# Two homes for a block's raw data, and four token rows computed one unit earlier

## The edit

The alpha rows get a second tile, q a second place (`odd_q`), and k alternates between two slots of `x_mid`. ScalarE no longer issues the loads of blocks 1 to 7: SyncE does, block 1 at the start of the program and block `b + 1` between the loads of unit `b - 2`. From block 3 on, rows 0 to 3 of a block are computed in steps 12 to 15 of the unit before (for the last block, two of them in steps 14 and 15), the others move to earlier steps, and GpSimd's decays follow their rows. Blocks 0 to 2 keep their steps.

```diff
+EARLY = {(-2, 1): (0, 1), (-2, 2): (2,), (-2, 4): (3,), (-2, 5): (4, 5), (-2, 6): (6, 7), (-2, 7): (8,), (-2, 8): (9,),
+         (-2, 9): (10,), (-2, 10): (11,)}
+STEADY = {(-3, 12): (0,), (-3, 13): (1,), (-3, 14): (2,), (-3, 15): (3,), (-2, 1): (4, 5), (-2, 2): (6, 7),
+          (-2, 4): (8,), (-2, 5): (9,), (-2, 7): (10,), (-2, 8): (11,)}
+FINAL = {(-3, 14): (0,), (-3, 15): (1,), (-2, 1): (2,), (-2, 2): (3,), (-2, 4): (4, 5), (-2, 5): (6, 7), (-2, 7): (8,),
+         (-2, 8): (9,), (-2, 9): (10,), (-2, 10): (11,)}
+def rows_at(u, s):
+    return [(b, i) for b in range(UNITS)
+            for i in (EARLY if b < 3 else STEADY if b < UNITS - 1 else FINAL).get((u - b, s), ())]
+def ends_at(u, s):
+    return [u + 2] if u + 2 < UNITS and s == (7 if 3 <= u + 2 < UNITS - 1 else 9) else []
+def keys_at(u, s):
+    return [u + 2] if u + 2 < UNITS and s == (10 if 3 <= u + 2 < UNITS - 1 else 11) else []
...
-        ba = sb("ba", [P, 2, ROWS, D])
+        ba = [sb("ba0", [P, 2, ROWS, D]), sb("ba1", [P, 2, ROWS, D])]
...
+        odd_q = sb("odd_q", [P, 2, ROWS, D])
+        bq = [<x_mid slot 5>, odd_q[:, :, :, :]]
+        bk = [<x_mid slot j> for j in (6, 4, 6, 4, 6, 4, 6, 6)]
...
+            def next_alpha(b):
+                if b >= 2:
+                    sp.wait_ge(s_qt, 3 * (b - 1))
+                    sp.wait_ge(s_kh, 5 * (b - 1))
+                    sp.wait_ge(s_dpad, b - 1)
+                if b < UNITS:
+                    raw(sp, ba[b % 2], alpha, b, s_ra[b % 2])
+            def next_q(b):
+                if b >= 2:
+                    sp.wait_ge(s_qo, 32 * (b - 1))
+                if b < UNITS:
+                    raw(sp, bq[b % 2], q, b, s_rq[b % 2])
+            def next_k(b):
+                done = b - 1 if b < UNITS - 1 else b
+                if done > 0:
+                    sp.wait_ge(s_ko, 32 * done)
+                    sp.wait_ge(s_kend, done)
+                if b < UNITS:
+                    raw(sp, bk[b], k, b, s_rk[b % 2])
...                                                  # SyncE's unit(u):
                     load_kS(n + 1)
                     load_tm(n + 1)
+                    next_q(b + 1)
                     load_kS(n + 2)
                     gap(a)
                     load_S(n + 2)
                     load_v(n + 2)
                     load_tm(n + 2)
+                    if b + 1 < UNITS - 1:
+                        next_k(b + 1)
                     load_kS(n + 3)
                     load_S(n + 3)
                     load_v(n + 3)
                     load_tm(n + 3)
+                    next_alpha(b + 1)
...
                     load_kS(n)
                     load_tm(n)
+                    if b + 1 == UNITS - 1:
+                        next_k(b + 1)
...                                                  # SyncE, before the first unit:
+            next_q(1)
+            next_k(1)
+            next_alpha(1)
...                                                  # ScalarE's loop over the steps:
-                if unit_ok(u + 3):
-                    if s == 12:
-                        next_alpha(u + 3)
-                    if s == 13:
-                        next_q(u + 3)
-                    if s == 14:
-                        next_k(u + 3)
...                                                  # GpSimd's slot(u, s):
+                for b, i in rows_at(u, s):
+                    if i < 3:
+                        decay_keys(b, i + 1)
+                        run_decays(b, i + 1)
+                    if i == 3:
+                        decay_queries(b)
                         whole_blocks(b)
-                    if s == at[8]:
+                    if i == 7:
                         over_second(b)
-                    if s == at[11]:
+                    if i == 11:
                         over_third(b)
```

More of the change, by code:

```diff
@@ L44 @@
 GROUPS = 2 * ROWS // SUB
-def block_slots():
-    return {1: (0, 1), 2: (2,), 4: (3,), 5: (4, 5), 6: (6, 7), 7: (8,), 8: (9,), 9: (10,), 10: (11,)}
+EARLY = {(-2, 1): (0, 1), (-2, 2): (2,), (-2, 4): (3,), (-2, 5): (4, 5), (-2, 6): (6, 7), (-2, 7): (8,), (-2, 8): (9,),
[11 more added lines that the diff above has]
+    return [u + 2] if u + 2 < UNITS and s == (10 if 3 <= u + 2 < UNITS - 1 else 11) else []
 def place(s):
@@ L121, in gated_attention_ffn @@
         mask = sb("mask", [P, 4])
-        bq = x_mid[:, 5].rearrange("p c t -> p (c t)").rearrange("p (h r d) -> p h r d", h=2, r=ROWS)
-        bk = x_mid[:, 6].rearrange("p c t -> p (c t)").rearrange("p (h r d) -> p h r d", h=2, r=ROWS)
+        odd_q = sb("odd_q", [P, 2, ROWS, D])
+        bq = [x_mid[:, 5].rearrange("p c t -> p (c t)").rearrange("p (h r d) -> p h r d", h=2, r=ROWS), odd_q[:, :, :, :]]
+        bk = [x_mid[:, j].rearrange("p c t -> p (c t)").rearrange("p (h r d) -> p h r d", h=2, r=ROWS)
+              for j in (6, 4, 6, 4, 6, 4, 6, 6)]
         x_in = x_mid[:, 7]
         staged = x_mid[:, 0:5].rearrange("p u c t -> p (u c t)")
-        ring = [ba[:, :, :, :].rearrange("p h r d -> p (h r d)")[:, j * DM:(j + 1) * DM] for j in range(3)] + \
+        ring = [ba[0][:, :, :, :].rearrange("p h r d -> p (h r d)")[:, j * DM:(j + 1) * DM] for j in range(3)] + \
                [prod[:, :, :, :].rearrange("p h r d -> p (h r d)")[:, j * DM:(j + 1) * DM] for j in range(3)]
@@ L134, in groups @@
             return t.rearrange("p h (g r) d -> p (h g) r d", r=SUB)
-        bq6, bk6, ba6, prod6 = groups(bq), groups(bk), groups(ba[:, :, :, :]), groups(prod[:, :, :, :])
+        bq6, bk6, ba6 = [groups(x) for x in bq], [groups(x) for x in bk], [groups(x[:, :, :, :]) for x in ba]
+        prod6 = groups(prod[:, :, :, :])
         sS6 = sS[:, :].rearrange("p (g x) -> p g x", g=GROUPS)
@@ L145, in gated_attention_ffn @@
         s_pzero, s_ident, s_i2, s_const, s_dzero = (sem(x) for x in ("s_pzero", "s_ident", "s_i2", "s_const", "s_dzero"))
-        s_rq, s_rk, s_ra = sem("s_rq"), sem("s_rk"), sem("s_ra")
+        s_rq, s_rk, s_ra = ([sem(f"{x}{j}") for j in range(2)] for x in ("s_rq", "s_rk", "s_ra"))
         s_prod, s_red = sem("s_prod"), sem("s_red")
@@ L248, in write_q @@
                 sp.wait_ge(s_qt, 3 * (b + 1))
-                write_rows(bq, d_q, s_qo)
+                write_rows(bq[b % 2], d_q, s_qo)
             def write_k(b):
@@ L254, in write_k @@
                     sp.wait_ge(s_tm, 64 * PAIRS * b)
-                write_rows(bk, d_k, s_ko)
+                write_rows(bk[b], d_k, s_ko)
             def write_e(b):
@@ L370, in store @@
                     sp.dma_start(out[t0:t0 + P, :], stage[c][:, :]).then_inc(s_out[c], 16)
-            raw(sp, bk, k, 0, s_rk)
-            raw(sp, ba, alpha, 0, s_ra, (2, 3))
+            raw(sp, bk[0], k, 0, s_rk[0])
+            raw(sp, ba[0], alpha, 0, s_ra[0], (2, 3))
             sp.wait_ge(s_pzero, 1)
@@ L587, in load_v0 @@
                     act.dma_start(vv[r0:r1, n], src.rearrange("(c t) d -> t c d", t=CHUNK)).then_inc(s_v[n], 16)
[L589 to L602, removed]
             def w_high(j):
@@ L684, in finish @@
                 if u == 5:
[L685 to L688, removed]
+                    act.wait_ge(s_qo, 32 * (UNITS - 1))
+                if u in (4, 6):
+                    act.wait_ge(s_ko, 32 * (u + 2))
+                    act.wait_ge(s_kend, u + 2)
                 for c in range(KM):
@@ L700, in finish @@
                     copy(dst, acc_ps[:, c, 0:U]).then_inc(s_acc_free, 1)
-            raw(act, bq, q, 0, s_rq)
-            raw(act, ba, alpha, 0, s_ra, (0, 1))
+            raw(act, bq[0], q, 0, s_rq[0])
+            raw(act, ba[0], alpha, 0, s_ra[0], (0, 1))
             load_v0(0)
@@ L743, in row @@
                 if i == 0:
-                    dve.wait_ge(s_rq, 64 * (b + 1))
-                    dve.wait_ge(s_rk, 64 * (b + 1))
+                    dve.wait_ge(s_rq[b % 2], 64 * (b // 2 + 1))
+                    dve.wait_ge(s_rk[b % 2], 64 * (b // 2 + 1))
                     if b:
@@ L753, in row @@
                 if i < SUB:
-                    keys, each = bk6[:, :, 0:i + 1, :], bq6[:, :, i:i + 1, :].to_broadcast([P, GROUPS, i + 1, D])
+                    keys, each = bk6[b][:, :, 0:i + 1, :], bq6[b % 2][:, :, i:i + 1, :].to_broadcast([P, GROUPS, i + 1, D])
                     of, sums = prod6[:, :, 0:i + 1, :], sS6[:, :, i:i + ROWS * i + 1:ROWS]
@@ L757, in row @@
                     j = i // SUB * SUB
-                    keys, each = bk[:, :, 0:j, :], bq[:, :, i:i + 1, :].to_broadcast([P, 2, j, D])
+                    keys, each = bk[b][:, :, 0:j, :], bq[b % 2][:, :, i:i + 1, :].to_broadcast([P, 2, j, D])
                     of, sums = prod[:, :, 0:j, :], sSh[:, :, i:i + ROWS * (j - 1) + 1:ROWS]
@@ L785, in key_ends @@
                 by = ebl[:, :, 0:D].rearrange("p h (o d) -> p h o d", o=1).to_broadcast([P, 2, ROWS, D])
-                nc.vector.tensor_tensor(prod[:, :, :, :], bk, by, ALU.mult).then_inc(s_kend, 1)
```

(50 more changed lines are left out.)

## The program it belongs to

```python
state = alpha[:, :, t, :, None] * state + einsum('bhd,bhe->bhde', k[:, :, t], v[:, :, t])   # for t in 768 tokens
y[:, :, t] = einsum('bhd,bhde->bhe', q[:, :, t], state)
x = y.transpose(0, 2, 1, 3).reshape(3072, 384)
h = x @ w_in;   g = where(h >= 1, h, where(h <= -1, 0, (h + 1) ** 2 / 4));   x = g @ w_out
h = x @ w_in2;  out = (h * clip(h + 3, 0, 6) / 6) @ w_out2
```

## Where the time went without the edit

| what | before |
|---|---|
| time, median of 3 | 1086.58 us |
| the profiled execution's own time, and its span | 1088.13 us, 1086.2 us |
| TensorE matmul busy, 0 to 130 us / 130 to 205 / 205 to 279 / 279 to 353 us | 53.5 / 62.4 / 71.9 / 71.3 us |
| granted clock of TensorE in the last three of these stretches | 0.89 / 0.98 / 1.00 |
| share of the 16 DMA engines, 42 to 48 us / 48 to 56 / 116 to 122 / 122 to 130 us | 0.91 / 1.12 / 0.99 / 1.12 |
| VectorE, ScalarE, GpSimd busy over the span | 597.4, 438.4, 261.4 us |

### Its profile

One profiled execution on the slowest core, in us unless ns is written; L12 is line 12 of the kernel. 1 busy time (PEld: TensorE's weight loads), 2 busy tenths in 40 slices (PEclk: granted clock), 3 DMA queues, 4 the chain that ended last, 5 costly groups with the idle time before them and its releaser, 6 DMA issues.

```text
span 1086.2 us, 24095 instructions
## 1 busy us (share of the span) xinstructions
PE 958.4 (88%) x9864; PEld 931.8 (86%) x9864; DVE 597.4 (55%) x1176; ACT 438.4 (40%) x849; POOL 261.4 (24%) x296
## 2 busy tenths in 40 slices
PE   0025669999999999999999999999999999999998
PEld 0025668998989889988899999999999999999998
DVE  6637649688586685875864447533333333333332
ACT  1001425544544445444455455433333333333333
POOL 5233332353332322533320124210101010101000
PEclk9999989999999999999999999999999999999999
DMA  8563762642735426336334314000000000000000
GB/s 188 145 124 64 159 119 43 154 79 63 153 64 137 85 43 164 77 93 117 61 92 73 74 37 131 23 1 23 1 22 23 1 23 1 22 1 23 1 22 22
DMA packets 164909, 74.61 MB, mean 69 GB/s; under 512 B 132864, under 2 KB 150976, under 8 KB 164800
## 3 DMA queue, kind: packets, MB, share of 16 engines
q1 hardware_dynamic: 154576, 57.15, 23.5%
q10 hardware_dynamic: 10224, 15.93, 6.4%
HBM read 51.12 MB, written 20.74 MB: 66 GB/s over the span
## 4 chain that ended last, share of the span: by engine, by line
PE 60%; issue 18%; POOL 8%; DVE 6%; DMA 3%; ACT 3%; ACTq 2%; SPq 0%; POOLq 0%; DVEq 0%
PE h_ps L516 10%; PE acc_ps L516 9%; PE h_ps L518 9%; PE h_ps L517 9%; PE acc_ps L517 9%; PE acc_ps L518 9%; ACTq L238 2%; DVE prod L760 2%; POOL ba L957 2%; POOL x_mid L951 2%; DVE h_ps L885 1%; POOL q L1015 1%; ACT g L669 1%; PE at_ps L458 1%; ACT g L672 1%
## 5 line engine op out<-in xcount | busy, mean ns | idle before, releaser
L885 DVE SCALAR_TENSOR_TENSOR h_ps<-g,h_ps 128x384 f32<-128x384 f32 x256 | 143.4, 560 | 287.6 <-ACT g L674 179.4
L582 ACT ACTIVATE g_hi<-h_ps 128x384 fp32r<-128x384 f32 x256 | 125.5, 490 | 168.9 <-DVE h_ps L885 168.2
L674 ACT ACTIVATE g<-h_ps,half_bias 128x384 f32<-128x384 f32 x128 | 74.5, 582 | 170.6 <-PE h_ps L518 170.6
L516 PE MATMUL acc_ps<-g_hi,wb_hi 128*128 128x384 f32 x384 | 136.5, 356 | 7.2 <-ACT x_mid L582 6.2
L516 PE MATMUL h_ps<-x_hi,wa_hi 128*128 128x384 f32 x384 | 137.3, 357 | 0.0
L518 PE MATMUL h_ps<-x_hi,wa_lo 128*128 128x384 f32 x384 | 133.5, 348 | 0.0
L517 PE MATMUL h_ps<-x_lo,wa_hi 128*128 128x384 f32 x384 | 133.5, 348 | 0.0
L517 PE MATMUL acc_ps<-g_lo,wb_hi 128*128 128x384 f32 x384 | 130.3, 339 | 0.0
L518 PE MATMUL acc_ps<-g_hi,wb_lo 128*128 128x384 f32 x384 | 130.0, 339 | 0.0
L669 ACT ACTIVATE g<-h_ps,half_bias 128x384 f32<-128x384 f32 x128 | 74.6, 582 | 133.5 <-PE h_ps L518 112.0
L517 PE MATMUL acc_ps<-wa_lo,g_hi 128*128 128x384 f32 x384 | 128.3, 334 | 0.0
(11 more groups left out here) (125 smaller groups left out, 1729.2 us busy)
## 6 DMA issues: line engine op xcount, KB each, us to landing
pT<-d_p SPq DMA_DIRECT2D x32, 168.0 KB, 2.9
x_mid<-in_q ACTq DMA_DIRECT2D x32, 144.0 KB, 3.9
d_k<-x_mid SPq DMA_DIRECT2D x16, 288.0 KB, 2.5
d_q<-x_mid SPq DMA_DIRECT2D x16, 288.0 KB, 3.2
d_e<-prod SPq DMA_DIRECT2D x16, 288.0 KB, 3.8
kS<-d_e SPq DMA_DIRECT2D x64, 72.0 KB, 3.1
tm<-d_q SPq DMA_DIRECT2D x64, 72.0 KB, 2.9
tm<-d_k SPq DMA_DIRECT2D x64, 72.0 KB, 2.7
```

The lines of the kernel that those rows point to most:

```text
L516: nc.tensor.matmul(out_ap, hi_l, hi_r, start=start, stop=False, skip_group_check=True)
L582: return nc.scalar.activation(dst, src, ACT.Copy, **kw)
L674: nc.scalar.activation(g[:, s % 2, :], h_ps[:, s % HBANKS, 0:U], ACT.Relu, bias=half_bias[:, 1:2], scale=1.0).then_inc(s_sq, 1)
L885: nc.vector.scalar_tensor_tensor(full, g[:, s % 2, :], ops[0], full, ops[1], ops[2]).then_inc(s_g, 1)
```

## Expected

From about 130 us TensorE bounds the kernel; before that, in the fill, a chain through block stage, DRAM store and load back. 1086.6 less 6 (fill) and 3 (steady units) gave about 1077.5 us, range 1066 to 1087 us.

## Timing with the edit

Run time went up by 1.3%.

The changed kernel takes 1100.95 us against 1086.5 us: 1.0129 times as long (95% interval 1.0094 to 1.0163), slower by about 14 us. The profiled execution took 1102.61 us, its span is 1100.8 us.

What follows compares the result with a forecast made beforehand.

Steps and rivals of the forecast that it cites:

- moving rows to steps 12 to 15 only shifts VectorE work that has room: Steady units: rows of the next block computed in steps 12 to 15 were given no cost in the sum.
- The rival that the prediction gave for a slower kernel: Steady units: SyncE's extra issues and VectorE-GpSimd row hand-overs lose 2 us in six units, fill gains 3; 1093 us; slower: 0.09.
- The fill: Before about 130 us: waits for d_e, tm and kS shrink towards medians without raw loads beside them; 6 us, at most 8.5.
- The allowance for the store of d_p: Fill: 6 us taken instead of at most 8.5, since this strided store stays beside the chain's transfers.
- TensorE's waits for `pT`: Steady units: 9.7 us of waiting for VectorE left unchanged, as the row ahead of that step stays as long.
- The waits for ScalarE's copy out of the accumulators: Steady units: ScalarE loses twelve issues a unit before emptying the accumulators; half of TensorE's 6.2 us taken, 3 us.

## Afterwards

### Why the prediction was wrong

The main cause: rows 0 to 3 of a block were put into steps 12 to 15 of the unit before, but the tile for the sums of scores stayed single. The reduction of row 0 had to wait until the scores of the block before were stored, 35.5 us over five blocks; GpSimd's decays waited for the rows, the third `x_lo` of a unit stood behind them in GpSimd's queue, and TensorE, which bounds the kernel, stood idle for 37.9 us in four units and ran at half its clock for 20 us behind these stops. With rows back at their old steps the kernel took 1051.5 instead of 1101 us, so the early rows cost 49 us; with a second tile for the sums and `x_lo` ahead of the decays it took 1053.6 us with the rows still early.

- The step that failed is "moving rows to steps 12 to 15 only shifts VectorE work that has room". VectorE had the room: with the two edits just named, the early rows cost nothing that can be told. But a row needs more than that: its product goes to `prod`, its sums to `sS`, and it ends in a decay on GpSimd. The change gave q, k and alpha a second home; the wait for the store at row 0, unchanged in the code, showed that the sums had one, and that this store is the last of SyncE's four jobs behind the end of a block. At step 1 of the next unit it was done (in the kernel before, issued by 285.5 us, the row's sums at 292.4); at step 12 it had just begun (271.62 and 271.77 us in the changed kernel).
- The rival that the prediction gave for a slower kernel named the place, VectorE and GpSimd handing rows to each other in short steps, but priced it at 2 us a unit and 1093 us in all. It was 8 to 11 us in four units: the rival counted the length of the hand-over and not the store. The hand-over alone is also real: with the second tile and the old queue order TensorE still waited 3.1 us a unit, and the kernel took 1073.0 us.
- The fill was right in mechanism and small in size. Expected were 6 us, 8.5 at most, as the store of d_e and the loads behind it no longer stand beside raw loads; the first accumulator matmul came 9.2 us earlier (120.7 instead of 129.9 us), and loading blocks 1 and 2 late again, with rows at their old steps, cost 9.9 us (one run). All of it reached the end, as the prediction said: from that matmul on, both kernels need 928.7 us. The allowance for the store of d_p, which stays beside these transfers, was not needed.
- TensorE's waits for `pT`, 9.7 us, were left as they were: wrong, the changed kernel has 0.8 us of them. The prediction saw that a wait for GpSimd goes, but took the VectorE row ahead of `pT` to stay as long. The diff moves one GpSimd function, `over_second`, from row 8's step to row 7's; beside it and the GpSimd product behind it row 8's product took 2.69 us, without them 0.95 us. Putting the function back alone, with rows at their old steps, cost 14.7 us, more than the 11.6 us of waits that came back.
- The waits for ScalarE's copy out of the accumulators, 6.2 us, were taken at half, 3 us; 1.2 us of them are left. Giving ScalarE its loads of blocks 3 to 7 back, with rows at their old steps, cost 6.2 us, with 4.4 us of such waits; the mechanism is right, and half was too little.
- The clock was left out of the sum. A long wait takes time twice: in 205 to 575 us the changed kernel is idle for 31.1 us at a mean granted clock of 0.95, the one with rows at their old steps for 1.7 us at 1.00. By the Trainium skill, "TensorE: Matmul & The Clock Gate", Part 1, a gate passes only half of the clock's pulses to an array that has not been busy; the trace agrees: behind 8 us of idle time the granted clock is 0.50 and the matmuls start 0.32 us apart, at 1.00 they start 0.17 us apart.

Together: the fill some 10 us, `over_second` 15 and ScalarE's queue 6 make 31 of the 33 us that the change gains without early rows, where the prediction summed 9; the early rows cost 49 us, which turns this gain into the 14 us of loss that were measured (the kernel before took 1084.4 us beside these runs and 1086.5 beside the changed kernel). Each term comes from a kernel of its own, so overlaps between them are not resolved, and the steps of the other block work that moved with the rows (`whole_blocks`, one step earlier) were not tried alone.

### What to carry to other kernels

Before work is moved ahead of a block's boundary, list everything it writes, not only what it reads: each tile that still holds the last block's result needs a second home or an earlier store, and the wait that was free at the old place shows which. Then look at what stands behind the moved work in each in-order queue; an operation that the bounding engine needs goes ahead of work that only has to be done some time. A wait can also come from how long an operation takes beside another engine's, so a row's length is not fixed when its neighbour moves. A change that ends slower can hold several gains: here two edits turned 1.3% slower into 2.8% faster.

### What the runs showed of the hardware

- Where a VectorE product of two SBUF operands and a GpSimd product overlapped, one of them kept its time and the other took longer by about the overlap. VectorE paid in row 8's product, 128x768, 2.69 us instead of 0.95 us, once a unit, in the kernel before and again when `over_second` was put back, with GpSimd's two products at their usual 1.00 us; and in the product of the key ends, 128x1152, 2.46 us in the changed kernel (262.79 to 265.25 us) around a GpSimd `x_lo` (263.01 to 264.03 us), where such a product with no GpSimd beside it takes 1.35 us (84.12 us of the kernel before). GpSimd paid at 325.59 us of the kernel with `over_second` put back: its `x_lo`, 0.99 to 1.02 us elsewhere, took 2.16 us beside the key ends' product (325.53 us), which took 1.35 us. By the Trainium skill, "GPSIMD Engine Reference", section 1 (Specifications), GpSimd shares its SBUF interfaces with VectorE, and VectorE instructions with two SBUF inputs contend with it; these durations agree.
- Issuing alone can be long: the eight transfers of d_p, 18 KB each, keep SyncE's queue for 5.32 us (271.62 us of the changed kernel), and the wait behind the last of them is then only 2.06 us. Eight issues of the other three jobs stand ahead of them in the same queue, so the tile that the last job stores comes free last.
